# Rearranged seams around the routed expert blocks: transposes of two blocks on TensorE, pads from two queues, nine last scatters, and matmuls of constants in idle stretches

**Trace summary.** One profiled execution on the slowest core, in us unless ns is written; L12 is line 12 of the kernel. 1 busy time (PEld: TensorE's weight loads), 2 busy tenths in 40 slices (PEclk: granted clock), 3 DMA queues, 4 the chain that ended last, 5 costly groups with the idle time before them and its releaser, 6 DMA issues.

```text
span 1399.4 us, 25462 instructions
## 1 busy us (share of the span) xinstructions
PE 1298.6 (93%) x7816; PEld 1091.0 (78%) x7817; DVE 955.5 (68%) x2208; ACT 495.2 (35%) x960; POOL 419.2 (30%) x368
## 2 busy tenths in 40 slices
PE   6999999999981999999999999993999999999999
PEld 5878778778760787878778778882789998989897
DVE  6877787787854788988888889893653434344432
ACT  4666766766751112121211212111132222323222
POOL 5443354464332504152341533502701010101000
PEclk9999999999995899999999999996999999999999
DMA  5543455355423527656476565714402020202000
GB/s 173 151 142 113 121 186 158 103 183 156 119 74 136 161 73 238 198 186 193 147 245 194 165 210 168 233 56 138 157 21 67 0 67 0 67 0 67 4 20 23
DMA packets 86972, 171.94 MB, mean 123 GB/s; under 512 B 11264, under 2 KB 38656, under 8 KB 86912
## 3 DMA queue, kind: packets, MB, share of 16 engines
q0 software_dynamic: 25792, 79.70, 17.8%
q1 hardware_dynamic: 27856, 66.26, 15.2%
q10 hardware_dynamic: 33264, 25.18, 6.1%
HBM read 143.54 MB, written 27.53 MB: 122 GB/s over the span
## 4 chain that ended last, share of the span: by engine, by line
PE 77%; DVE 9%; DMA 6%; issue 3%; POOL 2%; ACT 2%; ACTq 1%; DVEq 0%; POOLq 0%; SPq 0%
PE ps L1077 6%; PE ps L1092 5%; PE ps L1220 5%; PE ps L1165 4%; PE ps L1218 4%; PE ps L1202 4%; PE ps L1219 4%; PE ps L1203 4%; PE ps L1204 4%; PE ps L1154 4%; PE ps L1156 4%; PE ps L1167 4%; PE ps L1155 4%; PE ps L1166 4%; DMA xb<-x_routed 4%; DVE ps L909 3%
## 5 line engine op out<-in xcount | busy, mean ns | idle before, releaser
L909 DVE STREAM_TRANSPOSE ps<-ps 32x256 f32<-32x256 f32 x688 | 319.8, 465 | 19.0 <-PE ps L1156 8.4
L378 POOL TENSOR_TENSOR w_lo<-w_raw,w_hi 128x1024 fp32r<-128x1024 f32 x80 | 191.8, 2405 | 188.0 <-DMA w_hi<-chunks 122.0
L763 DVE TENSOR_REDUCE row_max<-ps 128x1 f32<-128x576 f32 x160 | 120.6, 754 | 72.9 <-PE ps L1069 70.6
L1154 PE MATMUL ps<-w_hi,xb_hi 128*128 x344 | 138.6, 403 | 27.4 <-DVE xb_lo L902 27.4
L1165 PE MATMUL ps<-w_hi,ht_hi 128*128 x344 | 138.4, 402 | 10.2 <-DVE ht_lo L918 10.2
L971 DVE TENSOR_SCALAR g_raw<-ex 128x384 f32<-128x384 f32 x96 | 43.6, 454 | 149.3 <-ACT ex L632 149.3
L517 ACT ACTIVATE e_sb<-ps,stat,exp_scale 128x576 f32<-128x576 f32 x160 | 134.2, 839 | 22.7 <-DVE stat L774 22.6
L1156 PE MATMUL ps<-w_hi,xb_lo 128*128 x344 | 138.0, 401 | 0.0
L1167 PE MATMUL ps<-w_hi,ht_lo 128*128 x344 | 137.5, 400 | 0.0
L1155 PE MATMUL ps<-w_lo,xb_hi 128*128 x344 | 137.0, 398 | 0.0
L1166 PE MATMUL ps<-w_lo,ht_hi 128*128 x344 | 136.2, 396 | 0.0
(11 more groups left out here) (179 smaller groups left out, 2421.1 us busy)
## 6 DMA issues: line engine op xcount, KB each, us to landing
w_raw<-chunks SPq DMA_DIRECT2D x80, 512.0 KB, 3.6
w_hi<-chunks POOLq DMA_DIRECT2D x16, 2048.0 KB, 12.7
xb<-x_routed ACTq DMA_DIRECT2D x180, 64.0 KB, 2.5
y_routed<-y_sb ACTq DMA_DIRECT2D x43, 256.0 KB, 2.5
k_raw<-k SPq DMA_DIRECT2D x32, 288.0 KB, 3.1
q_pair<-q POOLq DMA_DIRECT2D x32, 288.0 KB, 3.7
k_hi<-k POOLq DMA_DIRECT2D x32, 288.0 KB, 4.5
w_hi<-chunks POOLq DMA_DIRECT2D x16, 512.0 KB, 6.1
```

The lines of the kernel that those rows point to most:

```text
L378: nc.gpsimd.tensor_tensor(w_lo[:, col], w_raw[:, s, :], w_hi[:, col].bitcast(F32), ALU.subtract).then_inc(sm["chunk_lo"], 1)
L909: tr = nc.vector.transpose(ht[32 * c:32 * c + 32, :, rows], h_banks(par)[rows].rearrange("p n (k c i) -> p (n k) c i", c=4, i=32)[:, :, c, :])
L1154: pe.matmul(h_banks(par)[:, n, :], xb_hi[:, k, :], w_hi[:, at], start=(k == 0), stop=False)
```

**Old kernel.**

| | before |
|---|---|
| median of 3 runs | 1404.91 us (1402.5 to 1406.84) |
| profiled execution, own time | 1401.33 us |
| its span | 1399.4 us |
| TensorE busy | 1298.6 us, 93% |
| VectorE busy | 955.5 us, 68% |
| chain that ended last | PE 77%, DVE 9%, DMA 6%, issue 3% |
| VectorE transposes of h (L909) | 688, mean 465 ns |
| stretch 454 to 474 us | PE busy 16.09 of 20 us, granted clock 0.74 |
| stretch 480 to 500 us | PE busy 20.00 of 20 us, 87 matmuls, granted clock 1.00 |
| stretch 945 to 958 us | PE busy 8.17 of 13 us, granted clock 0.74 |
| stretch 958 to 978 us | PE busy 4.04 of 20 us, granted clock 0.62 |
| DMA share, 440 to 444 us | 0.98 to 1.02 of the 16 engines' time |

**Task.**

```python
attn_out = _attn_ref(q, k, v, tau)
x = attn_out.transpose(0, 2, 1, 3).reshape(2304, 512)
# experts: D = 512, F = 1024, E = 8
noisy_logits = x @ w_gate + np.log1p(np.exp(x @ w_noise)) * noise
top2 = np.argpartition(-noisy_logits, 2, axis=1)[:, :2]     # top2_w: softmax of the two
for e in range(E):
    for k in range(2):
        mask = top2[:, k] == e
        h = np.maximum(x[mask] @ w1[e], 0.0)
        out[mask] += top2_w[mask, k, None] * (h @ w2[e])
# dense: d_ff = 2048
h = x @ w_in
return np.where(h > 0, h, np.exp(np.minimum(h, 0)) - 1) @ w_out
```

**Modification.** It has five parts. The h of block 0 and of block 42 is turned by TensorE: ScalarE takes relu into an SBUF tile `h_sb`, and `h_transpose` makes 8 transposes against the identity in the middle of `first(1)` and of `second(41)`. The 8 pads are issued by ScalarE's and SyncE's queues, 4 each. The last batch's two scatters of 64 rows become one of 128 rows (rows and row numbers are copied to the upper half), so 9 scatters are left of 10. Blocks 0, 1 and 42 are taken out of the loops. TensorE multiplies a tile of ones by itself, 512 columns in bf16, into banks that nobody reads: 14 times once 39 scatters have landed, 6 times ahead of the last `second`, 36 times after it, and 9 times after each of the first two transposes of the dense stage.

```diff
@@ sync: SyncE's queue
+            sp.wait_ge(sm["pad_ready"], CREDIT + 2)
+            for e in range(1, NE, 2):
+                row = sp.value_load(pad_i[0:1, e:e + 1], min_val=0, max_val=NE * ROWS - P)
+                sp.dma_start(x_routed[bass.ds(row, P), :], e_sb[:, 0, 0:D]).then_inc(sm["padded"], 16)
@@ gpsimd
-            scatter(x_rows[(NB - 1) % 2], 0, 2 * NT, idx_last)
+            scatter(x_rows[(NB - 1) % 2], 0, 2 * KB, idx_last)
+            pool.wait_ge(sm["idx_merged"], CREDIT + 2)
+            pool.indirect_dma_start(
+                out=x_routed, out_offset=bass.IndirectOffsetOnAxis(ap=idx_last[:, KB:KB + 1], axis=0),
+                in_=x_rows[(NB - 1) % 2][:, KB, :], in_offset=None).then_inc(sm["scattered"], 16)
@@ scalar
+            copy(x_rows[(NB - 1) % 2][KTAIL:2 * KTAIL, KB, :], x_rows[(NB - 1) % 2][0:KTAIL, KB, :], "idx_merged")
             router_gap(NB - 1)
-            for e in range(NE):
+            for e in range(0, NE, 2):
...
+            def relu(b):
+                for n in range(FH):
+                    act.wait_ge(sm["s1_done"], CREDIT + b * FH + n + 1)
+                    act.wait_ge(sm["ht_done"], CREDIT + b)
+                    nc.scalar.activation(h_sb[:, n * 512:(n + 1) * 512], h_banks(b % 2)[:, n, :], ACT.Relu)\
+                      .then_inc(sm["relu_done"], 1)
...
-            act.wait_ge(sm["scattered"], 16 * NB * NT * 2)
+            act.wait_ge(sm["scattered"], 16 * (NB * NT * 2 - 1))
             load_x(0)
             x_high(0)
             load_x(1)
-            act.wait_ge(sm["s1_done"], CREDIT + FH)
+            relu(0)
             x_high(1)
             load_x(2)
             h_high(0)
-            with act.Fori(1, BLOCKS) as b:
+            with act.Fori(1, BLOCKS - 1) as b:
...
+            relu(BLOCKS - 1)
+            store_y(BLOCKS - 2)
+            h_high(BLOCKS - 1)
             store_y(BLOCKS - 1)
@@ vector
-            hidden(0, 0)
-            with dve.Fori(0, BLOCKS // 2) as b2:
+            x_low(1)
+            h_low(0)
+            dve.wait_ge(sm["xlo_done"], CREDIT + 2)
+            x_turn(2)
+            with dve.Fori(0, BLOCKS // 2 - 1) as b2:
                 hidden(b2 * 2 + 1, 1)
                 hidden(b2 * 2 + 2, 0)
+            hidden(BLOCKS - 2, 1)
+            h_low(BLOCKS - 1)
@@ tensor
+            def h_transpose(b, n):
+                pe.wait_ge(sm["relu_done"], CREDIT + FH * n)
+                for f in range(FC):
+                    tr = pe.transpose(ht[:, f, :], h_sb[:, f * P:(f + 1) * P], ident[:, :])
+                tr.then_inc(sm["ht_done"], 1)
+
+            def idle_matmuls(n, bank):
+                for _ in range(n):
+                    pe.matmul(ps[:, bank, :], ones[:, :], ones[:, :].unsqueeze(1).to_broadcast([P, 4, P]), start=True, stop=True)
+
-            def first(b, par, reuse):
+            def first(b, par, reuse, turn=False):
...
                 for n in range(FH):
+                    if turn and n == 1:
+                        h_transpose(b - 1, 1)
...
-            def second(b):
+            def second(b, turn=False):
...
                 for k in range(FC):
+                    if turn and k == FC // 2:
+                        h_transpose(b + 1, 2)
...
+            pe.wait_ge(sm["scattered"], 16 * (NB * NT * 2 - 1))
+            idle_matmuls(14, Y_BANK)
             first(0, 0, False)
-            with pe.Fori(0, BLOCKS // 2) as b2:
-                for b, par in ((b2 * 2 + 1, 1), (b2 * 2 + 2, 0)):
+            first(1, 1, False, turn=True)
+            second(0)
+            with pe.Fori(0, BLOCKS // 2 - 1) as b2:
+                for b, par in ((b2 * 2 + 2, 0), (b2 * 2 + 3, 1)):
                     first(b, par, True)
                     second(b - 1)
+            first(BLOCKS - 1, 0, True)
+            second(BLOCKS - 2, turn=True)
+            idle_matmuls(6, 1)
             second(BLOCKS - 1)
+            idle_matmuls(36, 3)
...
             for j in range(GT):
                 comb_transpose(0, j)
+                if j < GT - 1:
+                    idle_matmuls(9, 3)
```

More of the change, by code:

```diff
@@ L65, in build_program @@
     COMB_AT = [7, 10, 13]
-    assert TT == NG * GT and N == TT * P
+    assert KTAIL == P // 2 and TT == NG * GT and N == TT * P
     def rows_of(j):
@@ L179, in build_program @@
         y_sb = sb("y_sb", [P, D], F32, m)
+        h_sb = sb("h_sb", [P, F], F32, m)
         m.close()
@@ L242, in build_program @@
             xt_tp xt_ev part_done gate_ev gate_done g_copied z_neg z_exp z_ln gap_ready gap_exp taken_done rank_done rank_read
-            idx_ready scattered pad_ready padded tab_done
-            chunk_lo x_loaded xt_done xhi_done xlo_done s1_done ht_done hhi_done hlo_done
+            idx_ready idx_merged scattered pad_ready padded tab_done
+            chunk_lo x_loaded xt_done xhi_done xlo_done s1_done relu_done ht_done hhi_done hlo_done
             s2_done y_ev y_stored ot_last
@@ L698, in bc, with router_step @@
                 return x.unsqueeze(2).to_broadcast([P, NT, NE])
-            def router_step(r, step, idx=idx_now):
+            def router_step(r, step, idx=idx_now, merge=False):
                 z = g_sb[:, :, NE:2 * NE]
@@ L751, in router_step @@
                     link(nc.vector.tensor_reduce(idx_f[:, :, :], picked[:, :, :, :], AX.X, ALU.add))
-                    nc.vector.tensor_copy(idx[:, :], idx_f[:, :, :].rearrange("p k j -> p (k j)"))\
-                      .then_inc(sm["idx_ready"], 1)
+                    cast = nc.vector.tensor_copy(idx[:, :], idx_f[:, :, :].rearrange("p k j -> p (k j)"))
+                    cast.then_inc(sm["idx_ready"], 1)
+                    if merge:
+                        dve.wait_ge(sm["idx_ready"], CREDIT + r + 1)
+                        nc.vector.tensor_copy(idx[KTAIL:2 * KTAIL, KB:KB + 1], idx_f[0:KTAIL, 1, KB:KB + 1])\
+                          .then_inc(sm["idx_merged"], 1)
                 if step == 12:
@@ L834, in _ @@
             for step in range(RANK_STEP):
-                router_step(NB - 1, step, idx_last)
+                router_step(NB - 1, step, idx_last, True)
             dve.wait_ge(sm["rank_done"], CREDIT + 1)
```

**Effect.** The kernel needs nearly the same time, 0.45% less.

The changed kernel took 1395.68 us (median of 10 runs, 1392.56 to 1403.65), the kernel before 1402.65 us beside it (10 runs, 1398.62 to 1406.84). The ratio is 0.9955, 95% interval 0.9935 to 0.9976: 0.45% faster, about 6.3 us (the two medians differ by 7.0 us).

What follows compares the result with a forecast made beforehand. TensorE was taken to bound the kernel away from the seams, so only the seams could give time: 1404.9 - 5.3 (entry) - 2.7 (exit) = 1397 us, range 1393.5 to 1401.5.

Steps and rivals of the forecast that it cites:

- The first product: Block 0's first product, at the entry: 24 matmuls take 5.6 us instead of 8.6 behind constants, 3 us less.
- The first turn: From the end of block 0's first product to its second product: 9.3 us instead of 10.4, 1.1 us less.
- Pads and scatters: At the entry: two queues and nine scatters bring the last pad's landing forward by about 1.2 us only.
- The exit: Last second product: still starts about 950.2 us, takes 5.7 us instead of 8.4 if the clock holds; 2.7 us less.
- The dense stage: After the last block: 2 us gained ahead of the gather near 1010 us are given back as waiting.

**Why the prediction came out nearly right, and where it was wrong.**

**The main cause.** The kernel gained 0.45% (0.9955, 0.9935 to 0.9976) because two short stretches around the routed blocks became shorter: 6.1 us at the entry, from the cast of the last row numbers to the first block's second product, and 3.3 us at the exit, from the start of the last but one second product to the end of the last. Some 2.6 us were given back in the dense stage, most of it as low clock behind a wait. The spans of the two traces differ by 7.5 us. Below, `second(0)` is the second product of block 0, "constants" are the matmuls of ones, and the turn is the transposing of h between the two products of a block.

| | predicted | in the two traces | what brings it |
|---|---|---|---|
| attention stage | 0 | -0.7 | differs from run to run |
| pads and scatters | 1.2 | 1.6 | nine scatters, 1.3 us alone |
| load's issue to first product | 0 | -0.1 | differs from run to run |
| first product of block 0 | 3.0 | 2.8 | 14 constants |
| from its end to `second(0)` | 1.1 | 1.8 | turn and constants together |
| blocks between | 0 | 1.4 | not traced to the change; the other kernels lie between 465.0 and 467.4 us, after 464.5, before 465.9 |
| exit | 2.7 | 3.3 | turn on TensorE |
| dense stage | 0 | -2.6 | wait of 6.6 us, then low clock |
| sum | 8.0 | 7.5 | |

**The number.** That 8.0 and 7.5 us lie so close is in part luck. The two stretches gave 9.4 us and not 8.0, the dense stage took 2.6 us, and another 0.7 us came from stages that the change leaves alone. The medians give less than the traces, 6.3 us by the ratio. And the forecast of 1397 us started from 1404.91 us, the median of three executions; with ten the kernel before stands at 1402.65 us, from which the same sum leads to 1394.7 us, beside 1395.68 us measured.

**The first product.** The prediction took 24 matmuls from 8.6 to 5.6 us by constants ahead of them. This was right: 5.85 us. In all four traces of kernels with the constants it took 5.85 to 5.9 us; in the four without, 8.6, 8.4, 7.8 and 7.3 us, so that the constants are worth 1.5 to 2.8 us, by where the clock rises without them. The granted clock was 0.50 over most of this product before (window 454 to 460 us), and 1.00 after. The Trainium skill, page "TensorE: Matmul & The Clock Gate", section "Part 1: The HAM clock gate", says that this gate takes two levels only, 1.2 and 2.4 GHz; the traces agree, with matmuls of this product 0.43 us and 0.23 us apart.

**The first turn.** The prediction made 9.3 us from 5.6 us of matmuls, 1.5 us of transposes and 2.2 us of waiting, in place of 10.4 us. It measured 8.6 us: the eight transposes took 0.8 us of TensorE's time, not 1.5. It took two parts of the change at once, which the prediction did not see. With the turn on TensorE but no constants it stayed at 10.2 us, since the matmuls beside it ran partly at the low clock (0.66 in a window of 4 us): without constants the clock rose late in the first product and fell again soon behind it, in all four traces; with constants but VectorE's turn it was 10.4 us, since 16 transposes of 0.465 us set it. Each alone brings 0.3 us or less, both bring 1.8 us in two traces of three; in the third (the kernel with the dense wait filled) the clock fell over the 2.10 us between the products of blocks 0 and 1, and it took 10.1 us.

**Pads and scatters.** The prediction said that the bytes stay the same, so that two queues and nine scatters bring only 1.2 us. They brought 1.6 us, nearly all of it from the scatters: taking away the tenth scatter alone gave 1.3 us and the second queue alone 0.1 us. The DMA engines were full here before (share 0.98 to 1.02 from 440 to 444 us), and the last pad landed 3.1 us after its issue in place of 4.4 us once the tenth scatter was gone, so the tenth scatter delayed the pads as well, though it carried only 64 rows. How it does so, with the bytes unchanged, stays open.

**The exit.** The prediction kept the start of the last second product at about 950.2 us and let the constants and the short gap hold the clock. That the clock can hold over a short gap was borne out, but the evidence given for it was not sound: in the kernel before it did stay at 1.00 over the 2.8 us behind the first product, but it was 0.50 from 467.8 us on, 1.5 us after the matmuls had begun again. And the constants had no part in it. The product took 5.8 us in place of 8.4 us with the six constants and 5.9 us without them, where it stood behind an empty gap of 3.2 us. With the constants and VectorE's turn, 3.5 us of gap were left and the product ran its first 6 us at the low clock, 8.6 us in all. The turn on TensorE shortens the stretch between the last two second products from 4.8 to 3.2 us: all four traces with it held the clock there (exit 15.6 to 15.7 us), all four without it lost it (18.1 to 19.2 us). Only one of the four with it left the 3.2 us empty. The product's start also came 0.8 us sooner in relation to the start of the second product of block 41, since the transposes cost about 0.8 us there and not 1.4.

**The dense stage, the step that failed.** The prediction said that TensorE's lead would turn into waiting for a gather behind the weight load, at no cost. The first half held: from the last block's end to the second group's transposes all eight traced kernels took 55.9 to 56.9 us, with constants or without. The second half did not: a wait is not free when the clock falls at it. The changed kernel waited 6.6 us there, where the kernel before waited 1.6 us, then ran 12 matmuls 0.32 us apart and not 0.18 us (1.8 us), and two at 0.4 us in place of 0.23 each (0.35 us). Its transposes were slower too, 1.11 us and not 0.66, but that cost nothing: the first matmul came 0.86 us after their start in both. From the transposes to the end it took 386.6 us, against 384.5 us before. Filling the same wait with 28 matmuls of constants brought this to 384.6 us, 2.0 us back: that shows the clock, and not the wait, to be the cost. The eight traces agree: 384.5 or 384.6 us in the five that kept the full clock, 386.0, 386.0 and 386.6 us in the three that lost it. The other 0.5 us lie in the chain of store, gather and weight load and are within its spread.

How much of this loss the change itself brings is less sure. The clock fell behind waits of 6.6 and 3.0 us and held behind 0.6, 1.5, 1.6 and 1.6 us; but with nine scatters alone in the kernel before, a wait of 1.66 us was enough, and that execution lost 1.5 us with no constants and no lead. The kernel before can lose it as well, then, and one trace of each does not tell how often either does.

**The 54 constants of the dense stage** are no gain. Without them the whole kernel took 1394.86 us (ratio to before 0.995), the same as with them within the intervals. They did not even give a warm start: at 966.64 us, 1.7 us behind the last transposes, the clock was low (0.57 in the window 966 to 970 us). That they lengthen the wait is not shown: without them it was 3.0 us in the kernel that keeps the other constants and 0.6 us in the kernel with none, whose TensorE instructions in this stage are the same; and with constants alone in the kernel before, the 54 included, it was 1.5 us.

**What stays open.** Why the clock fell in one gap and held in another of the same length or longer: it held over 3.2 us ahead of the last second product; over the same 2.1 us between the products of blocks 0 and 1 it held in the changed kernel and was low behind them with the dense wait filled; over 2.8 us there it held with the constants alone, and was low behind them with nine scatters alone. The kernel with constants alone had only 1.5 us of wait in its dense stage because its TensorE went more slowly to that place, with waits of 0.7 us for VectorE; what set those was not tried. And the whole times of the changed kernel and of the three made from it lie within each other's intervals: the shares above rest on stages of one trace of each kernel, not on whole times. Stages at full clock agree among kernels with the same part to about 0.1 us at the entry and the exit; stages partly at the low clock differ by up to 1.3 us.

**What to carry to other kernels.**

Give a stretch that ends behind a wait its price at the clock that it will have after the wait. Time saved ahead of a wait that another chain sets brings nothing, and if the clock falls at that wait, the next matmuls lose, here 1.5 to 2 us. Shorten a gap before you fill it: with the turn on TensorE the clock held over an empty gap, with constants in the longer gap it did not. And cut small changes at events of the trace: here the stage before the change moved by 9 us among executions, the changed stages by 0.1 us at full clock. Before you call a loss or a gain in such a stage the change's own, look at more than one trace of the kernel before: its products at the low clock differed by 1.3 us.

**What the runs showed of the hardware.**

- TensorE's clock was granted in full again at the last second product after 3.20 us without any matmul, and was at its low level after 3.53 us and after 4.83 us. After a gap of 2.10 us in the second block of one execution it was low as well (first matmul 0.79 us, window 468 to 472 us at 0.58), and so it was in the kernel with nine scatters alone after 2.85 us (first matmul 0.79 us, window 466 to 470 us at 0.57) and behind a wait of 1.66 us (window 1016 to 1019 us at 0.50). A gap's length alone does not tell.
- Constants in bf16, 512 columns, at full clock: 36 in 7.94 us, 0.221 us each, their weight loads included; in float32r, with their weight loads, the kernel's own 512 columns stood 0.233 us apart. The Trainium skill, page "TensorE: Matmul & The Clock Gate", section "Wait — 56ns, not 53.3ns?", gives 215.7 ns for 512 columns at full clock and 426.7 ns at the low one; the low one agrees (0.427 us), the full one is somewhat below both.
- An indirect scatter occupied GpSimd for 1.27 us from issue to issue, with 128 rows, and 1.23 us with 64 (the two last of the kernel before, issued at 442.08 and 443.31 us).
